# Moving one group of matmuls past a fill at the beginning of each half

## The chip, the cores and the metric

The kernel runs on one core of a Trainium2 chip. The metric is the device time of one execution in microseconds (us), the median of the runs shown.

## The reference

The input `x` (4 sequences of 4096 tokens, 192 channels) first goes through a short causal mixing over 7 taps with softmax weights per head, and the result through a two-layer network whose middle is a gate:

```
w = softmax(weight_gen)                       # over 7 taps, 8 heads
out = einsum('bshk,bskhg->bshg', w, x_unf)    # x_unf: 7 shifted copies of x
h = out @ w_in                                # 192 -> 2048
g = h * clip(h + 3, 0, 6) / 6
return g @ w_out                              # 2048 -> 192
```

All of it is float32 (16384 tokens). The kernel keeps the accuracy by splitting each operand into a high part and the rest (`_hi`, `_lo`).

## The kernel before

The 16384 tokens are worked on in 16 rounds (`PAIRS`) of two halves; a half is 512 tokens (`N`). In a half the 2048 middle channels are cut into 16 tiles of 128, and two tiles make a duo, so that a half has 8 duos and a round 16. Duos are counted by `d`, and `h = d % 8` is the place of a duo in its half.

TensorE (PE) has two kinds of work. A **fill** computes two tiles of `h` into two PSUM banks of `work`: ten matmuls, five passes for the upper 64 rows of the array and five for the lower 64, issued in turn. A duo needs two fills: `fill_first` (lines 708 for the upper rows and 709 for the lower) and `fill_second` (lines 719 and 720). After it, ScalarE (ACT) takes `relu` (line 444), VectorE (DVE) forms the gated product (line 545), ACT rounds it to `g_hi` (line 449), and DVE takes the rest, `g_lo` (line 550). The second kind of work, in `multiply`, takes a finished tile to the output: a tile has two parts (`part`: which 64 rows serve which bank), a part has two groups, and a **group** is four matmuls, two with `g_hi` (line 741) and two with `g_lo` (line 744), that add to two of the four banks of `sums`. The change's title calls such a group a set.

Which groups run behind which fill is written out by hand in `parts_after(d, second_fill)`. With `before = 2d-4`, `recent = 2d-3` and `new = 2d-2` (tile numbers), a stage in the middle of a half is one fill and four groups. At a half's beginning the order differs: behind the second fill of `h = 1` stand two groups, behind the first fill of `h = 2` four, behind the second fill of `h = 2` six, and from there on four each time.

PE's order is held by semaphores. `fill_first` of duo `d` waits (`bank_free`) until `g_lo` of tile `2d-3` is done, since it overwrites that tile's bank. A tile's first group waits for the tile's `g_lo`. The first tile of a half also waits for `out_staged`, bank by bank: at `h = 1` ACT (line 474) and DVE (line 573) empty the four `sums` banks of the half before. `multiply` waits for the `multiply` before it (`turned`), and `fill_second` for its own `fill_first`.

Round 0 and the last round are written out; rounds 1 to 14 are a hardware loop on PE whose body runs from `d = 3` to `d = 18`. So the loop's branch stands right behind the groups of the second fill of `h = 2`, and the first thing behind the branch is `fill_first` of `h = 3`. GpSimd (POOL) mixes the taps for the next round, and SyncE issues the DMAs.

Of the kernel before, what the change touches and what calls it, by code (L numbers as in the profile page):

```python
# [72 lines left out]
TRANSPOSE_PARTS = 2  # L73


def slot(m):

    return (m // TILES) % 2, m % TILES


def in_first_round(q):

    return isinstance(q, int) and q == 0


def bank_of(q, m):

    return (m if in_first_round(q) and m < 2 * TRANSPOSE_DUO else m + 2) % BANKS


def parts_after_transposes(d, second_fill):

    return {(6, 0): [(10, 0)], (6, 1): [(10, 1), (11, 0)], (7, 0): [(11, 1)], (7, 1): [(12, 0)]}[d, second_fill]


def parts_after(d, second_fill):

    h = d % HALF_DUOS
    before, recent, new = 2 * d - 4, 2 * d - 3, 2 * d - 2
    if second_fill:  # L100
        return {1: [(recent, 1)], 2: [(before, 1), (recent, 1), (new, 0)]}.get(h, [(recent, 1), (new, 0)])
    return {2: [(before, 0), (recent, 0)]}.get(h, [(before, 1), (recent, 0)])


def turns_before(q, d, second_fill):

    ended = (d > HALF_DUOS + 1) + (d > DUOS + 1)
    transposes = 0 if in_first_round(q) and d < TRANSPOSE_DUO else TRANSPOSE_PARTS
    return 1 + 2 * (DUOS - 1) * q + 2 * (d - FIRST_DUO) + second_fill - ended + transposes


def skipped(m, last):

    return last and m >= ROUND


def tiles_done(q, m):

    return ROUND * q + m + 1


def duos_filled(q, d):

    return tiles_done(q, 2 * d + 1) // 2


def inputs_split(q, half):

    return 3 * (2 * q + half + 1)
# [7 lines left out]
def attended(q, half):  # L137

    return 2 * q + half
# [35 lines left out]
def block_b(t, half, odd, upper):  # L175


    cols = t.xt_b[upper * DB:(upper + 1) * DB, half, :].rearrange("p (i o c) -> p i o c", o=2, c=P)
    return cols[:, :, odd, :]
# [474 lines left out]
def tensor_program(nc, pe, t, s):  # L654
# [28 lines left out]
    def products(q, m, r):  # L683

        half, j = slot(m)
        bank = t.work[bank_of(q, m)]
        rows = ROWS[r]
        cols = slice(j * P, (j + 1) * P)
        hi_b = bank.rearrange("p (i o c) -> p i o c", o=2, c=P)[:, :, r, :]
        return [(bank[:], t.w_in[rows, 0, 0, cols], t.xt_a[rows, half, 0, :]),  # L690
                (bank[:], t.w_in[rows, 0, 0, cols], t.xt_a[rows, half, 1, :]),
                (bank[:], t.w_in[rows, 1, 0, cols], t.xt_a[rows, half, 0, :]),
                (bank[:], t.w_in[rows, 0, 1, cols], t.xt_b[rows, half, :]),
                (hi_b, t.w_in[rows, 1, 1, cols], block_b(t, half, r, r))]

    def bank_free(q, m, last=False):

        if not skipped(m, last):
            pe.wait_ge(s.g_lo_ready, tiles_done(q, m))

    def fill_first(q, d, last=False):

        if skipped(2 * d, last):
            return
        if d % HALF_DUOS == 0:
            pe.wait_ge(s.xt_lo_ready, inputs_split(q, d // HALF_DUOS))
        for i, (upper, lower) in enumerate(zip(products(q, 2 * d, 0), products(q, 2 * d + 1, 1))):
            nc.tensor.matmul(*upper, start=(i == 0), stop=False)  # L708
            ins = nc.tensor.matmul(*lower, start=(i == 0), stop=False)  # L709
        ins.then_inc(s.filled_first, 1)  # L710

    def fill_second(q, d, last=False):

        if skipped(2 * d, last):
            return
        pe.wait_ge(s.filled_first, duos_filled(q, d))
        both = list(zip(products(q, 2 * d + 1, 0), products(q, 2 * d, 1)))
        for i, (upper, lower) in enumerate(both):
            ins_upper = nc.tensor.matmul(*upper, start=False, stop=(i == len(both) - 1))  # L719
            ins_lower = nc.tensor.matmul(*lower, start=False, stop=(i == len(both) - 1))  # L720
        ins_upper.then_inc(s.filled[1], 1)
        ins_lower.then_inc(s.filled[0], 1)

    def multiply(q, tiles, odd_first, turns, first=False, by_sets=False):


        if turns is not None:
            pe.wait_ge(s.turned, turns)
        order = [(m, part, group) for m, part in tiles for group in range(2)]
        if by_sets:  # L730
            order = sorted(order, key=lambda o: o[2])
        for i, (m, part, group) in enumerate(order):
            j = slot(m)[1]
            if part == 0 and group == 0:
                pe.wait_ge(s.g_lo_ready, tiles_done(q, m))
            sets = [(n, ROWS[(n + odd_first) % 2]) for n in (2 * group, 2 * group + 1)]
            last_part = j == TILES - 1 and part == 1
            for n, rows in sets:
                if j == 0 and part == 0 and not first:
                    pe.wait_ge(s.out_staged, GT * 2 * q + GT * (m // TILES - 1) + n + 1)  # L740
                nc.tensor.matmul(t.sums[n][:, 0:2 * D], t.g_hi[rows, m % G_SLOTS, n * P:(n + 1) * P],  # L741
                                 t.w_out[rows, j, :], start=(j == 0 and part == 0), stop=False)
            for n, rows in sets:
                ins = nc.tensor.matmul(t.sums[n][:, D:2 * D], t.g_lo[rows, m % G_SLOTS, n * P:(n + 1) * P],  # L744
                                       t.w_out[rows, j, 0:D], start=False, stop=last_part)
            if last_part:
                ins.then_inc(s.sums_ready, 1)
            elif i == len(order) - 1:
                ins.then_inc(s.turned, 1)

    def duo(q, d, last=False):
        bank_free(q, 2 * d - 3, last)
        fill_first(q, d, last)
        starts = d % HALF_DUOS == FIRST_DUO
        multiply(q, parts_after(d, 0), 1, None if starts else turns_before(q, d, 0), by_sets=starts)
        fill_second(q, d, last)
        multiply(q, parts_after(d, 1), 0, turns_before(q, d, 1))

    def first_fill(d):

        waits = [(s.xt_hi_ready, 1), (s.w_in_lo, 1), (s.xt_lo_ready, 1), (s.xt_lo_ready, 3), None]
        passes = [0, 2, 1, 3, 4]
        both = list(zip(products(0, 2 * d, 0), products(0, 2 * d + 1, 1)))
        for i, wait in zip(passes, waits):
            if wait is not None and d == 0:
                pe.wait_ge(*wait)
            nc.tensor.matmul(*both[i][0], start=(i == 0), stop=False)
            ins = nc.tensor.matmul(*both[i][1], start=(i == 0), stop=False)  # L768
        ins.then_inc(s.filled_first, 1)

    pe.wait_ge(s.ident_ready, 1)
# [4 lines left out]
    for k in range(K):  # L776
        pe.wait_ge(s.tap_ready, k + 1)
        transpose_tap(k)
    first_fill(0)
    fill_second(0, 0)  # L780
    first_fill(1)
    fill_second(0, 1)
    pe.wait_ge(s.w_out_lo, 1)
    multiply(0, [(0, 0)], 1, None, first=True)
    multiply(0, [(1, 0)], 1, 1)
    pe.wait_ge(s.w_in_lo, 2)
    bank_free(0, 1)
    fill_first(0, FIRST_DUO)
    fill_second(0, FIRST_DUO)
    multiply(0, parts_after(FIRST_DUO, 1), 0, 2)  # L790

    for d in range(FIRST_DUO + 1, FIRST_DUO + 1 + DUOS):
        for g in range(1, GROUPS):
            if slot(2 * d)[1] == g * EARLY and d < HALF_DUOS:
                pe.wait_ge(s.w_in_lo, g + 1)
            if d == 2 * g + 1:
                pe.wait_ge(s.w_out_lo, g + 1)
        if d == TRANSPOSE_DUO:
            bank_free(0, 2 * d - 3)
            pe.wait_ge(s.attn_ready, attended(0, 1))  # L800
            transpose_half(0)
            multiply(0, parts_after(d, 0), 1, turns_before(0, d, 0) - TRANSPOSE_PARTS)
            transpose_half(1)
            multiply(0, [(2 * d - 3, 1)], 0, turns_before(0, d, 1) - TRANSPOSE_PARTS)
        if d in (TRANSPOSE_DUO, TRANSPOSE_DUO + 1):
            if d == TRANSPOSE_DUO:
                bank_free(0, 2 * d - 1)
            else:
                pe.wait_ge(s.xt_lo_ready, inputs_split(0, 1))
            fill_first(0, d)  # L810
            multiply(0, parts_after_transposes(d, 0), 1, turns_before(0, d, 0))
            fill_second(0, d)
            multiply(0, parts_after_transposes(d, 1), 0, turns_before(0, d, 1))
        else:
            duo(0, d)
# [3 lines left out]
    for d in range(FIRST_DUO + 1, DUOS + 2):  # L819
        duo(PAIRS - 1, d, last=True)  # L820
# [138 lines left out]
```

## Time and profile before

| what | value |
|---|---|
| median of 3 runs | 1167.03 us (1166.53 to 1169.72) |
| the profiled execution's own time | 1167.52 us |
| its span from first to last instruction | 1165.7 us |
| mean granted TensorE clock | 0.996 of full speed |
| PE busy | 1148.3 us (99%) |
| weight loads (PEld) busy | 1137.2 us (98%) |
| DVE / ACT / POOL busy | 788.0 / 665.2 / 784.6 us |
| group of costliest matmuls (line 741) | 661.0 us busy, 2.0 us idle before |

An engine's busy time is the time in which at least one of its instructions ran. In rows of the timeline the first number is the start in us from the beginning of the span, the second the length, then come engine, line, operation, output and input tile, shapes, and "x" the number of instructions put into one row; a bracket at the end gives the engine's idle time before the row and what ended it. The row by stretches gives the stretch, its length, the busy time of PE, PEld, DVE, ACT and POOL with their numbers of instructions, the granted TensorE clock, the share of the DMA engines' time, and GB/s.

### The profile page before, as it was taken

Reading aid. Unit: us, or ns where it says so; the run is one execution under the profiler, and the core shown is the slowest. Engines: PE = TensorE matmul, PEld = TensorE weight load, DVE = VectorE, ACT = ScalarE, POOL = GpSimd, SP = SyncE. Lnnn points to the kernel's source line nnn. Section 1 sums busy time; section 2 is a strip of 40 time slices with the busy share of each in tenths; the row PEclk is TensorE's granted clock in tenths of the full one; section 3 lists DMA queues with packets and bytes.
Section 4 is the critical chain, followed back from the end, with each engine's and each line's share of the span. In section 5 each row is a group of like instructions: output and inputs, shape, how many; then the busy total and the mean of one; then the engine's idle time right before and its main releaser. Section 6 shows DMA issues by size and latency. Waiting matters only on the chain.

```text
span 1165.7 us, 33881 instructions
## 1 busy us (share of the span) xinstructions
PE 1148.3 (99%) x13504; PEld 1137.2 (98%) x13504; DVE 788.0 (68%) x1419; ACT 665.2 (57%) x1273; POOL 784.6 (67%) x530
## 2 busy tenths in 40 slices
PE   7899999999999999999999999999999999999997
PEld 5899999999999999999999999999999999999997
DVE  6976666667757677666676766667676676666664
ACT  3555555655656555555655656556556555565554
POOL 5985977678675787757777576786757877576000
PEclk9999999999999999999999999999999999999999
DMA  9013031311303132031311213122031310211100
GB/s 234 12 42 98 29 83 27 96 41 46 76 14 96 41 83 53 23 73 41 96 41 41 69 27 96 41 57 71 22 82 41 89 48 25 62 41 41 42 15 15
DMA packets 57833, 65.97 MB, mean 57 GB/s; under 512 B 8399, under 2 KB 50895, under 8 KB 55883
## 3 DMA queue, kind: packets, MB, share of 16 engines
q1 hardware_dynamic: 57803, 65.55, 21.7%
q8 instruction: 21, 0.34, 0.1%
q14 instruction: 9, 0.07, 0.0%
HBM read 41.14 MB, written 24.38 MB: 56 GB/s over the span
## 4 chain that ended last, share of the span: by engine, by line
PE 95%; DVE 2%; DMA 2%; SPq 1%; ACT 0%; issue 0%; DVEq 0%; ACTq 0%
PE sums L741 44%; PE work L708 13%; PE work L719 13%; PE work L720 12%; PE work L709 12%; DMA w_out_raw<-moe_w_out_dram 2%; PE sums L744 1%; DVE w_out L615 1%; DVE g_lo L550 1%; DVE work L545 0%; ACT g_hi L449 0%; SPq L279 0%; DVE w_in L609 0%; SPq L271 0%; SPq L277 0%
## 5 line engine op out<-in xcount | busy, mean ns | idle before, releaser
L741 PE MATMUL sums<-w_out,g_hi 64*128 64x384 f32 x4096 | 661.0, 352 | 2.0 <-DVE g_lo L550 1.5
L744 PE MATMUL sums<-w_out,g_lo 64*128 64x192 f32 x4096 | 612.9, 248 | 1.1 <-issue 1.1
L741 PEld LDWEIGHTS sums<-w_out,g_hi 64*128 64x128 f32 x4096 | 553.0, 184 | 6.3 <-issue 2.7
L744 PEld LDWEIGHTS sums<-w_out,g_lo 64*128 64x128 f32 x4096 | 558.4, 187 | 0.0
L545 DVE SCALAR_TENSOR_TENSOR work<-relu,work 128x512 f32<-128x512 f32 x512 | 331.2, 692 | 312.7 <-ACT relu L444 310.7
L444 ACT ACTIVATE relu<-work 128x512 f32<-128x512 f32 x512 | 279.3, 601 | 330.6 <-PE work L720 330.1
L449 ACT CAST g_hi<-work 128x512 fp32r<-128x512 f32 x512 | 300.8, 588 | 81.3 <-DVE work L545 78.8
L550 DVE TENSOR_TENSOR g_lo<-work,g_hi 128x512 fp32r<-128x512 f32 x512 | 330.1, 687 | 14.4
L252 POOL TENSOR_TENSOR pool_acc<-pool_acc,pool_prod 128x768 f32<-128x768 f32 x155 | 286.6, 1849 | 0.0
L250 POOL TENSOR_TENSOR pool_prod<-x_in,w_soft 128x768 f32<-128x768 f32 x150 | 232.8, 1552 | 0.2
L708 PE MATMUL work<-xt_a,w_in 64*128 64x512 f32 x762 | 226.4, 403 | 3.7 <-DVE g_lo L550 2.2
L719 PE MATMUL work<-xt_a,w_in 64*128 64x512 f32 x768 | 229.4, 404 | 0.2
L720 PE MATMUL work<-xt_a,w_in 64*128 64x512 f32 x768 | 229.6, 404 | 0.0
L709 PE MATMUL work<-xt_a,w_in 64*128 64x512 f32 x762 | 226.6, 403 | 0.0
L387 POOL TENSOR_TENSOR xt_a<-stage,xt_a 128x512 fp32r<-128x512 f32 x30 | 38.6, 1288 | 186.6 <-ACT xt_b L455 186.6
L720 PE MATMUL work<-xt_b,w_in 64*128 64x512 f32 (+1 forms) x512 | 130.4, 333 | 0.0
L719 PE MATMUL work<-xt_b,w_in 64*128 64x512 f32 (+1 forms) x512 | 130.3, 333 | 0.0
L709 PE MATMUL work<-xt_b,w_in 64*128 64x512 f32 x508 | 129.0, 333 | 0.0
L708 PE MATMUL work<-xt_b,w_in 64*128 64x512 f32 x508 | 129.0, 333 | 0.0
L708 PEld LDWEIGHTS work<-xt_a,w_in 64*128 64x128 f32 x762 | 121.9, 185 | 4.5 <-DVE g_lo L550 2.4
L719 PEld LDWEIGHTS work<-xt_a,w_in 64*128 64x128 f32 x768 | 123.6, 186 | 1.9 <-PE work L768 1.0
L720 PEld LDWEIGHTS work<-xt_a,w_in 64*128 64x128 f32 x768 | 123.6, 186 | 0.3
(61 smaller groups left out, 1006.2 us busy)
## 6 DMA issues: line engine op xcount, KB each, us to landing
x_in<-x_dram SPq DMA_DIRECT2D x60, 336.0 KB, 5.7
turned_dram<-stage SPq DMA_DIRECT2D x30, 384.0 KB, 2.4
out_dram<-x_first SPq DMA_DIRECT2D x120, 96.0 KB, 1.8
stage<-turned_dram SPq DMA_DIRECT2D x120, 64.0 KB, 1.9
stage<-turned_dram SPq DMA_DIRECT2D x120, 32.0 KB, 1.8
w_raw<-weight_gen_dram SPq DMA_DIRECT2D x60, 56.0 KB, 5.3
w_out_raw<-moe_w_out_dram SPq DMA_DIRECT2D x1, 1152.0 KB, 18.4
x_first<-x_dram SPq DMA_DIRECT2D x2, 384.0 KB, 5.4
```

The source lines that it names most:

```text
L250: eng.tensor_tensor(prod[k % 3], x_tap(x, half, k), w_tap(t, half, k), ALU.mult).then_inc(step, 1)
L252: eng.tensor_tensor(acc, acc, prod[(k - 1) % 3], ALU.add).then_inc(step, 1)
L444: nc.scalar.activation(t.relu[:, m % 2, :], t.work[bank_of(q, m)][:], ACT.Relu, bias=3.0).then_inc(s.relu_ready, 1)
L449: nc.scalar.copy(t.g_hi[:, m % G_SLOTS, :], t.work[bank_of(q, m)][:]).then_inc(s.g_hi_ready, 1)
L545: nc.vector.scalar_tensor_tensor(bank[:], t.relu[:, m % 2, :], 6.0, bank[:], ALU.min, ALU.mult).then_inc(s.gated, 1)
L550: nc.vector.tensor_tensor(t.g_lo[:, m % G_SLOTS, :], t.work[bank_of(q, m)][:], f32(t.g_hi[:, m % G_SLOTS, :]), ALU.subtract).then_inc(s.g_ ...
L708: nc.tensor.matmul(*upper, start=(i == 0), stop=False)
L709: ins = nc.tensor.matmul(*lower, start=(i == 0), stop=False)
L719: ins_upper = nc.tensor.matmul(*upper, start=False, stop=(i == len(both) - 1))
L720: ins_lower = nc.tensor.matmul(*lower, start=False, stop=(i == len(both) - 1))
L741: nc.tensor.matmul(t.sums[n][:, 0:2 * D], t.g_hi[rows, m % G_SLOTS, n * P:(n + 1) * P], t.w_out[rows, j, :], start=(j == 0 and part == 0), ...
L744: ins = nc.tensor.matmul(t.sums[n][:, D:2 * D], t.g_lo[rows, m % G_SLOTS, n * P:(n + 1) * P], t.w_out[rows, j, 0:D], start=False, stop=las ...
```

## The change

At a half's beginning one group changes its place. Of tile `new` at `h = 2` (tile 2 of the half), part 0, both groups stood behind the second fill of `h = 2`; now the first group stays there and the second comes behind the first fill of `h = 3`. Of part 1 of the same tile both groups stood behind the first fill of `h = 3`; now the second of them comes behind the second fill of `h = 3`. The stages at `h = 2` second fill, `h = 3` first fill and `h = 3` second fill so have 5, 4 and 5 groups, where they had 6, 4 and 4. `multiply` takes a written-out list of (tile, part, group) for that. The order behind the first fill of `h = 2`, which a sort made before, is now written out and is the same.

```diff
+def both(m, part):
+    return [(m, part, 0), (m, part, 1)]
...
     if second_fill:
-        return {1: [(recent, 1)], 2: [(before, 1), (recent, 1), (new, 0)]}.get(h, [(recent, 1), (new, 0)])
-    return {2: [(before, 0), (recent, 0)]}.get(h, [(before, 1), (recent, 0)])
+        parts = {1: both(recent, 1),
+                 2: both(before, 1) + both(recent, 1) + [(new, 0, 0)],
+                 3: [(before, 1, 1)] + both(recent, 1) + both(new, 0)}
+        return parts.get(h, both(recent, 1) + both(new, 0))
+    parts = {2: [(before, 0, 0), (recent, 0, 0), (before, 0, 1), (recent, 0, 1)],
+             3: [(before, 0, 1), (before, 1, 0)] + both(recent, 0)}
+    return parts.get(h, both(before, 1) + both(recent, 0))
...
-    def multiply(q, tiles, odd_first, turns, first=False, by_sets=False):
+    def multiply(q, order, odd_first, turns, first=False):
         if turns is not None:
             pe.wait_ge(s.turned, turns)
-        order = [(m, part, group) for m, part in tiles for group in range(2)]
-        if by_sets:
-            order = sorted(order, key=lambda o: o[2])
         for i, (m, part, group) in enumerate(order):
```

On PE's queue, the end of the written-out round 0 and the entry into the loop: the last rows behind the second fill of `h = 2`, the branch, and the first row of `fill_first` of `h = 3`. Before, with six groups (a group is two rows, one of `g_hi` and one of `g_lo`; the first two groups are left out here):

```order
L741 MATMUL sums<-w_out,g_hi 128x384 x2
L744 MATMUL sums<-w_out,g_lo 128x192 x2
L741 MATMUL sums<-w_out,g_hi 128x384 x2
L744 MATMUL sums<-w_out,g_lo 128x192 x2
L741 MATMUL sums<-w_out,g_hi 128x384 x2
L744 MATMUL sums<-w_out,g_lo 128x192 x2
L741 MATMUL sums<-w_out,g_hi 128x384 x2
L744 MATMUL sums<-w_out,g_lo 128x192 x2
L816 UNCONDITIONAL_BRANCH
L816 BRANCH_PREFETCH_HINT
L816 ISA
L708 MATMUL work<-xt_a,w_in 128x512
```

In the changed kernel the same place, again without the first two groups:

```order
L749 MATMUL sums<-w_out,g_hi 128x384 x2
L752 MATMUL sums<-w_out,g_lo 128x192 x2
L749 MATMUL sums<-w_out,g_hi 128x384 x2
L752 MATMUL sums<-w_out,g_lo 128x192 x2
L749 MATMUL sums<-w_out,g_hi 128x384 x2
L752 MATMUL sums<-w_out,g_lo 128x192 x2
L824 UNCONDITIONAL_BRANCH
L824 BRANCH_PREFETCH_HINT
L824 ISA
L719 MATMUL work<-xt_a,w_in 128x512
```

One group (four matmuls) fewer stands ahead of the branch and of the fill (lines 741, 744 and 708 are now 749, 752 and 719).

On PE's queue, inside the loop, the place behind the second fill of `h = 3`, up to the first fill of `h = 4`. Before:

```order
L720 MATMUL work<-xt_b,w_in 128x2x128
L728 REGISTER_ALU
L741 MATMUL sums<-w_out,g_hi 128x384 x2
L744 MATMUL sums<-w_out,g_lo 128x192 x2
L741 MATMUL sums<-w_out,g_hi 128x384 x2
L744 MATMUL sums<-w_out,g_lo 128x192 x2
L735 REGISTER_ALU
L741 MATMUL sums<-w_out,g_hi 128x384 x2
L744 MATMUL sums<-w_out,g_lo 128x192 x2
L741 MATMUL sums<-w_out,g_hi 128x384 x2
L744 MATMUL sums<-w_out,g_lo 128x192 x2
L699 REGISTER_ALU
```

In the changed kernel:

```order
L731 MATMUL work<-xt_b,w_in 128x2x128
L739 REGISTER_ALU
L749 MATMUL sums<-w_out,g_hi 128x384 x2
L752 MATMUL sums<-w_out,g_lo 128x192 x2
L749 MATMUL sums<-w_out,g_hi 128x384 x2
L752 MATMUL sums<-w_out,g_lo 128x192 x2
L749 MATMUL sums<-w_out,g_hi 128x384 x2
L752 MATMUL sums<-w_out,g_lo 128x192 x2
L743 REGISTER_ALU
L749 MATMUL sums<-w_out,g_hi 128x384 x2
L752 MATMUL sums<-w_out,g_lo 128x192 x2
```

The group that left the first place is here, and it stands ahead of the register operation (line 735, now 743) that prepares the wait for the new tile's `g_lo`. Nothing else differs on any engine: the number of instructions and of waits is the same.

## Rows read from the trace of the kernel before

**Rows 1.** The page's first part: the span and each engine's busy time.

```profile
span 1165.7 us, 33881 instructions
PE 1148.3 (99%) x13504; PEld 1137.2 (98%) x13504; DVE 788.0 (68%) x1419; ACT 665.2 (57%) x1273; POOL 784.6 (67%) x530
```

**Rows 2.** Busy times by stretches: the start, and most of the rounds.

```profile
0.00:52.50 52.50, 41.97 (x476) 35.32 (x478) 42.30 (x52) 24.69 (x41) 37.47 (x26) 0.93 0.56 137
...
75.00:1050.00 975.00, 975.00 (x11492) 975.00 (x11490) 660.11 (x1213) 567.72 (x1090) 702.97 (x476) 1.00 0.22 57
```

**Rows 3.** PE's waits from 52.5 us on: total, times, longest.

```profile
PE work L708 <- DVE g_lo L550: 2.2, 1, 2.2
PE sums L744 <- issue: 1.1, 1, 1.1
PE sums L741 <- PE sums L744: 0.3, 2, 0.2
```

**Rows 4.** Timeline of PE at a half's beginning: the stages' first rows, three passes.

```profile
136.21 0.42 PE L720 MATMUL work<-xt_a,w_in 64*128 64x512 f32 x1
136.30 0.42 PE L719 MATMUL work<-xt_a,w_in 64*128 64x512 f32 x1
...
137.83 0.42 PE L709 MATMUL work<-xt_a,w_in 64*128 64x512 f32 x1
...
140.04 0.42 PE L720 MATMUL work<-xt_a,w_in 64*128 64x512 f32 x1
...
140.30 0.39 PE L720 MATMUL work<-xt_a,w_in 64*128 64x512 f32 x1
...
140.54 0.39 PE L720 MATMUL work<-xt_a,w_in 64*128 64x512 f32 x1
...
142.83 0.42 PE L709 MATMUL work<-xt_a,w_in 64*128 64x512 f32 x1
...
145.03 0.42 PE L720 MATMUL work<-xt_a,w_in 64*128 64x512 f32 x1
...
147.24 0.42 PE L709 MATMUL work<-xt_a,w_in 64*128 64x512 f32 x1
```

**Rows 5.** Timeline of DVE at the same half's beginning.

```profile
138.21 1.15 DVE L573 SCALAR_TENSOR_TENSOR x_first<-sums,x_first 128x192 f32<-128x192 f32 x4 [0.65 <-ACT x_first L474]
...
140.72 1.29 DVE L550 TENSOR_TENSOR g_lo<-work,g_hi 128x512 fp32r<-128x512 f32 x2
...
143.42 1.29 DVE L550 TENSOR_TENSOR g_lo<-work,g_hi 128x512 fp32r<-128x512 f32 x2
147.06 1.29 DVE L545 SCALAR_TENSOR_TENSOR work<-relu,work 128x512 f32<-128x512 f32 x2 [2.35 <-ACT relu L444]
```

**Rows 6.** Timeline of DVE, then of PE, at the first half's beginning.

```profile
31.80 1.29 DVE L550 TENSOR_TENSOR g_lo<-work,g_hi 128x512 fp32r<-128x512 f32 x2
...
32.55 0.45 PE L741 MATMUL sums<-w_out,g_hi 64*128 64x384 f32 x2 [0.70 <-DVE g_lo L550]
...
33.24 0.47 PE L708 MATMUL work<-xt_a,w_in 64*128 64x512 f32 x1
```

**Rows 7.** Timeline of PE in round 0, before and after its second half begins.

```profile
61.36 0.41 PE L719 MATMUL work<-xt_a,w_in 64*128 64x512 f32 x1
61.37 0.41 PE L720 MATMUL work<-xt_a,w_in 64*128 64x512 f32 x1
...
63.53 0.41 PE L708 MATMUL work<-xt_a,w_in 64*128 64x512 f32 x1
...
69.49 0.41 PE L720 MATMUL work<-xt_a,w_in 64*128 64x512 f32 x1
...
69.59 0.41 PE L719 MATMUL work<-xt_a,w_in 64*128 64x512 f32 x1
```

**Rows 8.** Timeline of PE behind the loop's exit.

```profile
1098.67 0.25 PE L744 MATMUL sums<-w_out,g_lo 64*128 64x192 f32 x1 [1.07 <-issue]
```

More of the change, by code:

```diff
@@ L88, in bank_of @@
     return (m if in_first_round(q) and m < 2 * TRANSPOSE_DUO else m + 2) % BANKS
+def both(m, part):
+    return [(m, part, 0), (m, part, 1)]
 def parts_after_transposes(d, second_fill):
-    return {(6, 0): [(10, 0)], (6, 1): [(10, 1), (11, 0)], (7, 0): [(11, 1)], (7, 1): [(12, 0)]}[d, second_fill]
+    return {(6, 0): both(10, 0), (6, 1): both(10, 1) + both(11, 0), (7, 0): both(11, 1),
+            (7, 1): both(12, 0)}[d, second_fill]
 def parts_after(d, second_fill):
@@ L716, in fill_second @@
         pe.wait_ge(s.filled_first, duos_filled(q, d))
[L717 to L720, printed above, removed]
+        passes = list(zip(products(q, 2 * d + 1, 0), products(q, 2 * d, 1)))
+        for i, (upper, lower) in enumerate(passes):
+            ins_upper = nc.tensor.matmul(*upper, start=False, stop=(i == len(passes) - 1))
+            ins_lower = nc.tensor.matmul(*lower, start=False, stop=(i == len(passes) - 1))
         ins_upper.then_inc(s.filled[1], 1)
         ins_lower.then_inc(s.filled[0], 1)
-    def multiply(q, tiles, odd_first, turns, first=False, by_sets=False):
+    def multiply(q, order, odd_first, turns, first=False):
         if turns is not None:
             pe.wait_ge(s.turned, turns)
-        order = [(m, part, group) for m, part in tiles for group in range(2)]
-        if by_sets:
-            order = sorted(order, key=lambda o: o[2])
         for i, (m, part, group) in enumerate(order):
@@ L754, in duo @@
         starts = d % HALF_DUOS == FIRST_DUO
-        multiply(q, parts_after(d, 0), 1, None if starts else turns_before(q, d, 0), by_sets=starts)
+        multiply(q, parts_after(d, 0), 1, None if starts else turns_before(q, d, 0))
         fill_second(q, d, last)
@@ L762, in first_fill @@
         passes = [0, 2, 1, 3, 4]
-        both = list(zip(products(0, 2 * d, 0), products(0, 2 * d + 1, 1)))
+        pairs = list(zip(products(0, 2 * d, 0), products(0, 2 * d + 1, 1)))
         for i, wait in zip(passes, waits):
@@ L766, in first_fill @@
                 pe.wait_ge(*wait)
-            nc.tensor.matmul(*both[i][0], start=(i == 0), stop=False)
-            ins = nc.tensor.matmul(*both[i][1], start=(i == 0), stop=False)
+            nc.tensor.matmul(*pairs[i][0], start=(i == 0), stop=False)
+            ins = nc.tensor.matmul(*pairs[i][1], start=(i == 0), stop=False)
         ins.then_inc(s.filled_first, 1)
@@ L783, in tensor_program @@
     pe.wait_ge(s.w_out_lo, 1)
-    multiply(0, [(0, 0)], 1, None, first=True)
-    multiply(0, [(1, 0)], 1, 1)
+    multiply(0, both(0, 0), 1, None, first=True)
+    multiply(0, both(1, 0), 1, 1)
     pe.wait_ge(s.w_in_lo, 2)
@@ L803, in tensor_program @@
             transpose_half(1)
-            multiply(0, [(2 * d - 3, 1)], 0, turns_before(0, d, 1) - TRANSPOSE_PARTS)
+            multiply(0, both(2 * d - 3, 1), 0, turns_before(0, d, 1) - TRANSPOSE_PARTS)
         if d in (TRANSPOSE_DUO, TRANSPOSE_DUO + 1):
```

## The prediction

> **What bounds the kernel now.** I read the busy times first, then the busy times by stretches, then PE's waits, and last the timeline of one half's beginning. The reader should see in the busy times that PE is busy for 1148.3 of 1165.7 us while no other engine passes 788.0 [rows 1]. Since a busy PE need not be a PE that is held up by nothing, the stretches matter more: from 75 to 1050 us PE is busy for 975.00 of 975.00 us at full clock, with DVE at 660, and nearly all idle time lies in the first 52.5 us (52.50 less 41.97 is 10.5 us) [rows 2]. From 52.5 us to the end PE's waits come to 2.2 + 1.1 + 0.3 us, each at one or two places [rows 3]. So in the 30 or so half beginnings behind the start there is no PE wait that a change of order could shorten.
>
> The timeline of a half's beginning says how PE's time is made up. The first rows of the stages stand at 136.21 (second fill of h = 1, two groups), 137.83 (first of h = 2, four), 140.04 (second of h = 2, six), 142.83 (first of h = 3, four), 145.03 (second of h = 3, four) and 147.24 [rows 4]. The stages last 1.62, 2.21 and 2.79 us with 2, 4 and 6 groups: each two groups add 0.59 and 0.58. A group thus costs 0.29 us and a fill 1.04, and nothing is left over that would belong to a stage with many or few groups.
>
> **The change, part by part.**
>
> *The moved group.* There are 32 half beginnings (16 rounds of two). In each, one group of 0.29 us leaves the stage at 140.04 and, with the shift of one group of part 1 behind it, the stage at 145.03 gets one more. Before, the three stages take 2.79 + 2.20 + 2.21 = 7.20 us. After, 1.04 + 5 x 0.29 = 2.50, then 2.20, then 2.50: 7.20 us. By the steps of 0.59 and 0.58 this linearity is good to 0.01 us, or 0.3 us over 32.
>
> *The fill that now comes earlier.* `fill_first` of h = 3 starts 0.29 us earlier, at 142.54 in place of 142.83 [rows 4]. It waits for `g_lo` of tile 3 of the half. That is the second instruction of the row at 140.72, done at 140.72 + 1.29 = 142.01 [rows 5]. The margin falls from 0.82 to 0.53 us and stays positive; DVE's row depends on the fills of h = 1 and on emptying `sums` (138.21, 1.15 us), none of which the change moves. Were the margin gone, only the part by which `g_lo` came later would count, once per half.
>
> *The waits inside the stages.* The first group of tile 2 stays the fifth behind its fill, so its wait is where it was. Tile 4's first group now is the fourth behind the second fill of h = 3, not the third: with that fill 0.29 us earlier and one group more ahead, it stands at the same time as before, long after its `g_lo`, which ended by 143.42 + 1.29 = 144.71 even for tile 5 [rows 5]. Behind these waits only PE's own queue stands. The ACT and DVE work on tiles 6 and 7 starts up to 0.29 us earlier, since DVE waited 2.35 us there [rows 5]; its results meet a PE that isn't waiting for them. I cost all this at nothing; PE's own matmuls cover it.
>
> *The same banks twice in a row.* Behind the first fill of h = 3 group 0 of tile 2 now is followed by group 0 of tile 3, so two groups in succession add to the same two `sums` banks. No row shows that. The nearest are the passes of a fill, which add to one bank in succession: 0.24 us apart (140.30 and 140.54) [rows 4], against 512 columns at 2.4 GHz, 0.213 us: 0.03 over. A group is 384 + 192 columns per row half, 0.24 us, and takes 0.29: 0.05 over for two matmuls, or 0.025 each, with the banks changing. Same bank or other bank costs alike, so I take nothing. The bounds are 0 and 0.03 x 32 = 1.0 us.
>
> *The start.* In the first half PE waits 0.70 us for tile 2's `g_lo`, starts two groups at 32.55 and the fill at 33.24 [rows 6]. Now one group runs there. The fill waits for tile 3's `g_lo`, done at 31.80 + 1.29 = 33.09 [rows 6], and the first group had started 0.1 us behind its own release (half of 1.29 us behind 31.80); so the fill starts near 33.2, a gain of up to 0.05 us, and the group runs later, 0.29 us. Both end in the 2.2 us in which PE waits for DVE before the fill at about 52 us [rows 3], because DVE's work there is fed by ACT and by loads. Cost: nothing; without that cover, 0.3 us.
>
> *The loop.* The branch stands right behind the moved group's old place. In the 975 us without idle time lie 13 jumps back [rows 2], covered by the six groups (1.75 us) between the last fill and the branch; five (1.46 us) remain. Only leaving the loop shows a hole, 1.07 us "issue" [rows 8]: what follows the branch isn't there yet. One group fewer ahead of the exit and one more behind it may move this hole or shrink it: bounds 0 and 1.07 us of gain, and I take 0.
>
> The sum against the profiled execution's 1167.52 us is 0, with bounds of -1.07 and of +0.3 + 0.3 + 1.0 = +1.6. That execution lies 0.5 above the median of 1167.03, and the median is what is measured: **1167.0 us**.
>
> **The rivals.**
>
> *Faster: the two row halves fall into step.* A stage of four groups doesn't always take 2.21 us. In round 0 it takes 63.53 - 61.36 = 2.17 [rows 7]; there the upper half's fill (L719) leads the lower's (L720) by 0.01 to 0.02 us. At the second half's beginning this turns over: the lower leads by 0.10 (69.49 and 69.59) [rows 7], later by 0.09 (136.21 and 136.30) [rows 4], and a stage then takes 2.21. The five stages from 136.21 to 147.24, with 20 groups in all, take 11.03 us or 2.206 for one of four groups [rows 4], 0.036 more than 2.17. If the new order undid the lag, the 1020 us from 75 us to the loop's end would fall by 0.036 / 2.206: an estimate of 16.6 us, giving 1150.4. Against it: the turn comes with the first groups of h = 2, which wait bank by bank for DVE's four instructions (138.21, 0.29 us apart) [rows 5], and their order is unchanged. From the third fill on nothing in the change waits for one row half alone. The Trainium skill ("TensorE: Matmul & The Clock Gate", section "Part 3: Packing small matmuls — row/col tiling") says that matmuls start and end strictly in program order. By that rule there could be no such lag and this rival would have no chance. The trace differs: line 720 starts 0.09 us ahead of line 719 [rows 4], though 719 is written first, and the measurement decides. I give it 6 in 100.
>
> *Slower: the loop's jump back comes uncovered.* If five groups ahead of the branch were too few, or the loop's code, which now begins one group earlier, lay badly for its loading, each of the 13 jumps back would show what the exit shows: 13 x 1.07 = 13.9 us [rows 8], giving 1181.4. It decides from 0.27 us per jump (3.5 us in all). Against it: five groups still give 1.46 us of cover, more than the 1.07 us of the hole. The Trainium skill ("Runtime: NRT & Kernel Launch", section "Instruction fetch mechanics") says that a taken branch whose target isn't among the code at hand waits for a load. By that rule every jump back would pay, and the sum would be 1181.4. The trace doesn't agree so far: the 13 jumps back show no idle time [rows 2], and only the exit, which isn't taken, does. 4 in 100.
>
> *Slower by a wait for `g_lo` at h = 3.* It needs tile 3's `g_lo` to come 0.53 us later than now, and 0.11 us more in every half, to count as 3.5 us: 1171 or more. Nothing that feeds it moves. 2 in 100.
>
> *Faster otherwise*, by over 3.5 us: there are only about 3.6 us of waits behind the start in all [rows 3]. 2 in 100.
>
> **How the numbers follow.** A measurement of this kernel tells about 0.3% (3.5 us) from no change. The forecast, no change within that, has 0.86; faster has 0.06 + 0.02 = 0.08, slower 0.04 + 0.02 = 0.06. The likeliest case spans 1167.0 - 1.1 to 1167.0 + 1.6 by its costs, and the runs shown scatter from 1166.53 to 1169.72. With both, 1164.8 to 1169.8 holds nearly all of that case, and some 8 in 10 of all; the rivals on either side stay outside.
>
> **What would show it.** Right: between 75 and 1050 us PE is busy without a gap; stages of 2.50, 2.20 and 2.50 us at h = 2 and 3; the fill of h = 3 about 0.5 us behind tile 3's `g_lo`; the lower half still leading by 0.09. Wrong: stages of 2.17 us through the loop; an "issue" hole once per round at about 70 us' distance; a PE wait for `g_lo` at line 719 (the old 708) in every half.

## The result and the profile after

The changed kernel takes **1150.79 us** (median of 4 runs, 1149.8 to 1152.36), the kernel before on the same chip 1167.52 (median of 4, 1166.53 to 1169.72). The ratio is **0.9853**, with a 95% interval of 0.9838 to 0.9867: faster by 1.5%, far outside the forecast of no change. The profiled execution's span is 1149.2 us, 16.5 less than before.

Page of the changed kernel, first part, which answers to [rows 1]:

```profile
span 1149.2 us, 33881 instructions
PE 1129.2 (98%) x13504; PEld 1114.5 (97%) x13504; DVE 786.9 (68%) x1419; ACT 665.2 (58%) x1273; POOL 784.3 (68%) x530
```

Busy times by stretches of the changed kernel, the second row of [rows 2]:

```profile
75.00:1050.00 975.00, 975.00 (x11674) 971.30 (x11672) 670.69 (x1235) 576.47 (x1108) 717.30 (x485) 1.00 0.22 58
```

PE's waits in the changed kernel from 52.5 us on, the largest, as in [rows 3]:

```profile
PE sums L752 <- issue: 1.2, 1, 1.2
```

The reader is to see that no wait has gone: the hole of [rows 3] is there, and the 2.2 us for `g_lo` now end before 52.5 us and are counted there. PE has the same 13504 matmuls as before, it was busy for all of the 975 us and still is, at full clock both times, and yet it is busy for 19.1 us less in all. In the same 975 us it now gets through 11674 instructions, not 11492: 1.6% more. So a PE that is "busy" without a gap worked at two different paces.

The timeline of PE in the changed kernel shows the pace. These are the first rows of the stages at a half's beginning (lines 720 and 731 are the lower row half, 719 and 730 the upper), in one stage the third pass too, and last the same stage as at 101.77, 28 halves on:

```profile
101.77 0.41 PE L720 MATMUL work<-xt_a,w_in 64*128 64x512 f32 x1
...
134.91 0.41 PE L731 MATMUL work<-xt_a,w_in 64*128 64x512 f32 x1
...
136.51 0.41 PE L720 MATMUL work<-xt_a,w_in 64*128 64x512 f32 x1
...
136.64 0.41 PE L719 MATMUL work<-xt_a,w_in 64*128 64x512 f32 x1
...
138.68 0.41 PE L731 MATMUL work<-xt_a,w_in 64*128 64x512 f32 x1
...
139.16 0.39 PE L731 MATMUL work<-xt_a,w_in 64*128 64x512 f32 x1
...
141.13 0.41 PE L720 MATMUL work<-xt_a,w_in 64*128 64x512 f32 x1
...
143.30 0.41 PE L731 MATMUL work<-xt_a,w_in 64*128 64x512 f32 x1
...
145.75 0.41 PE L720 MATMUL work<-xt_a,w_in 64*128 64x512 f32 x1
...
147.92 0.41 PE L731 MATMUL work<-xt_a,w_in 64*128 64x512 f32 x1
...
1075.19 0.41 PE L720 MATMUL work<-xt_a,w_in 64*128 64x512 f32 x1
```

The stages of 2, 4, 5, 4, 5, 4 groups last 1.60, 2.17, 2.45, 2.17, 2.45, 2.17 us. Before, a stage of two took 1.62 and one of four 2.21 [rows 4]. Two things follow at once. The three stages with the moved group take 7.07 us in place of 7.20, and the stages that the change doesn't touch, as the one from 145.75 on, are shorter too. And the **lag** between the row halves is still there: the lower leads by 0.13 us (136.51 and 136.64), more than the 0.09 of before [rows 4]. So it isn't the lag that makes a stage long. The fill already shows the difference: its third pass comes 0.48 us behind its first (138.68, 139.16), where it was 0.50 (140.04, 140.54) [rows 4].

I call the two paces **short** (2.17 us for a stage of four) and **long** (2.21). The timeline of the kernel before shows where it turned long, behind round 0's first stage of six that has no wait in it (the 69.49 of [rows 7]), and the first rows of one and the same stage in two halves 28 apart:

```profile
72.23 0.41 PE L709 MATMUL work<-xt_a,w_in 64*128 64x512 f32 x1
...
74.42 0.42 PE L720 MATMUL work<-xt_a,w_in 64*128 64x512 f32 x1
...
76.63 0.42 PE L709 MATMUL work<-xt_a,w_in 64*128 64x512 f32 x1
...
102.53 0.42 PE L709 MATMUL work<-xt_a,w_in 64*128 64x512 f32 x1
...
1091.03 0.42 PE L709 MATMUL work<-xt_a,w_in 64*128 64x512 f32 x1
```

Up to 69.49 those of its stages of four that no wait disturbs take 2.17, the six 2.74, the next four 2.19 and from then on 2.21. The 28 halves from 102.53 to 1091.03 take 988.50 us, 35.30 each. In the changed kernel the same place stands at 101.77 and at 1075.19: 973.42 us, 34.76 or 34.77 each. The half is 0.54 us shorter, or 0.034 for each of its 16 stages. That is 15.08 of the 16.5 us. The rest is 0.76 ahead (0.29 of it before the six at 69.49) and 0.66 behind the 28 halves. None of the 0.66 lies ahead of the hole at the loop's exit, which comes 7.64 us behind their end before (1098.67 [rows 8]) and 7.71 here (1082.90); it lies behind the exit.

### The profile page after: what moved, and what is told of

The parts are those of the page before. It is cut to its first block, busy times and chain, and to the rows that moved or that the text cites. A ratio compares the mean times of both kernels' runs of the same rounds, so it can differ in the third digit from the quotient of the medians.

```text
span 1149.2 us, 33881 instructions
## 1 busy us (share of the span) xinstructions
PE 1129.2 (98%) x13504; PEld 1114.5 (97%) x13504; DVE 786.9 (68%) x1419; ACT 665.2 (58%) x1273; POOL 784.3 (68%) x530
## 4 chain that ended last, share of the span: by engine, by line
PE 95%; POOL 2%; DVE 2%; DMA 0%; ACT 0%; issue 0%; SPq 0%; DVEq 0%; POOLq 0%; ACTq 0%
PE sums L749 47%; PE work L719 15%; PE work L730 14%; PE work L731 9%; PE work L720 8%; PE sums L752 2%; POOL pool_prod L261 1%; POOL pool_acc L263 1%; DVE stage L644 1%; DMA x_first<-x_dram 0%; DVE g_lo L561 0%; POOL pool_acc L254 0%; DVE w_out L626 0%; DVE work L556 0%; ACT g_hi L460 0%
## 5 line engine op out<-in xcount | busy, mean ns | idle before, releaser
L749 PE MATMUL sums<-w_out,g_hi 64*128 64x384 f32 x4096 | 684.8, 351 | 3.7 <-DVE g_lo L561 3.3
L752 PE MATMUL sums<-w_out,g_lo 64*128 64x192 f32 x4096 | 635.8, 247 | 1.2 <-issue 1.2
L749 PEld LDWEIGHTS sums<-w_out,g_hi 64*128 64x128 f32 x4096 | 593.8, 184 | 8.5 <-DVE g_lo L561 4.8
L752 PEld LDWEIGHTS sums<-w_out,g_lo 64*128 64x128 f32 x4096 | 591.7, 187 | 0.0
L719 PE MATMUL work<-xt_a,w_in 64*128 64x512 f32 x762 | 221.8, 397 | 3.4 <-DVE g_lo L561 2.3
L730 PE MATMUL work<-xt_a,w_in 64*128 64x512 f32 x768 | 224.2, 398 | 0.2
L731 PE MATMUL work<-xt_a,w_in 64*128 64x512 f32 x768 | 224.2, 398 | 0.0
L720 PE MATMUL work<-xt_a,w_in 64*128 64x512 f32 x762 | 221.8, 397 | 0.0
L731 PE MATMUL work<-xt_b,w_in 64*128 64x512 f32 (+1 forms) x512 | 128.3, 330 | 0.0
L730 PE MATMUL work<-xt_b,w_in 64*128 64x512 f32 (+1 forms) x512 | 128.3, 330 | 0.0
L719 PE MATMUL work<-xt_b,w_in 64*128 64x512 f32 x508 | 127.2, 330 | 0.0
L720 PE MATMUL work<-xt_b,w_in 64*128 64x512 f32 x508 | 127.2, 330 | 0.0
```

## The experiments

The count theory: what sets the pace is the number of groups in the stages before. Its rivals: the lag between the row halves, and the order of the `sums` banks (with 5, 4, 5 the stages at the moved group begin and end with other banks than with 6, 4, 4). The table has the one time (or median) of each kernel and, from the first rows of the same stage 28 halves apart, the time of a half, which is free of the 2 us or so by which the start differs from execution to execution (the changed kernel's stage at 101.77 begins at 103.87 in its second profile, `after_again`).

| kernel | groups, second/first/second fill of `h` = 2, 3 | us | one half, us |
|---|---|---|---|
| before | 6, 4, 4 | 1167.52 | 35.30 |
| changed | 5, 4, 5 | 1150.79 | 34.77 |
| `e1` | 5, 4, 5, other order inside | 1153.39 | 34.77 |
| `e2` | 6, 4, 4, other order inside | 1168.03 | 35.31 |
| `e3` | 6, 4, 4, waits for two banks at once | 1167.35 | 35.31 |
| `e4` | 7, 4, 3 | 1169.57 | 35.23 |
| `e5` | 6, 4, 5, and 5, 2 behind later second fills | 1155.08 | 34.87 |
| `e6` | 5, 4, 5, and 5, 3 behind later second fills | 1161.26 | 35.07 |
| `e7` | 5, 2, 5, and more fives and twos | 1149.55 | 34.69 |

`e1` to `e4` ran on one occasion, where the kernel before took 1166.82 us (once); `e5` to `e7` and the changed kernel a second time on another, with 1167.21 before (median of 7). `e1` to `e6` have one time each, so that a difference of 1 or 2 us between totals says little; the pace is read inside each trace.

**The counts of the change, another order of banks (`e1_545_group0_first`).** Each stage moved by the change begins with group 0 (against the changed kernel):

```diff
-                 3: [(before, 1, 1)] + both(recent, 1) + both(new, 0)}
+                 3: [(recent, 1, 0), (before, 1, 1), (new, 0, 0), (recent, 1, 1), (new, 0, 1)]}
...
-             3: [(before, 0, 1), (before, 1, 0)] + both(recent, 0)}
+             3: [(before, 1, 0), (before, 0, 1)] + both(recent, 0)}
```

> Counts 5, 4, 5 as in the change, but each of these stages begins with group 0 and groups 0 and 1 alternate as far as they can. Count theory (the number of groups in the stages sets the cadence of a fill with four groups, 2.17 or 2.21 us): 2.17 us per stage through the loop, about 1151 us. Bank order theory (what matters is that a stage begins with group 1, that is with other banks of the sums): 2.21 us, about 1167 us.

1153.39 us, of which some 2 us lie in the start (its stage at the place of 69.20 begins at 71.06). Timeline of PE, a half's beginning, lower half:

```profile
453.49 0.41 PE L731 MATMUL work<-xt_a,w_in 64*128 64x512 f32 x1
...
455.95 0.41 PE L720 MATMUL work<-xt_a,w_in 64*128 64x512 f32 x1
...
458.12 0.41 PE L731 MATMUL work<-xt_a,w_in 64*128 64x512 f32 x1
...
460.57 0.41 PE L720 MATMUL work<-xt_a,w_in 64*128 64x512 f32 x1
```

2.46, 2.17, 2.45: short, as in the changed kernel. The order of the banks isn't what the gain hangs on.

**The counts of before, the order of banks turned (`e2_644_group1_first`).** The six now end in group 0 and the next stages begin with group 1 (against the changed kernel):

```diff
-                 2: both(before, 1) + both(recent, 1) + [(new, 0, 0)],
-                 3: [(before, 1, 1)] + both(recent, 1) + both(new, 0)}
+                 2: both(before, 1) + [(recent, 1, 1), (new, 0, 0), (new, 0, 1), (recent, 1, 0)],
+                 3: [(recent, 1, 1), (recent, 1, 0)] + both(new, 0)}
...
-             3: [(before, 0, 1), (before, 1, 0)] + both(recent, 0)}
+             3: [(before, 1, 1), (before, 1, 0)] + both(recent, 0)}
```

> Counts 6, 4, 4 as before, but the stage of six ends with group 0 and the two behind it begin with group 1, as in the change. Count theory: 2.21 us per stage, about 1167 us. Bank order theory: 2.17 us, about 1151 us.

1168.03 us. Timeline of PE behind a six, both row halves:

```profile
460.96 0.42 PE L720 MATMUL work<-xt_a,w_in 64*128 64x512 f32 x1
461.00 0.42 PE L719 MATMUL work<-xt_a,w_in 64*128 64x512 f32 x1
...
463.17 0.42 PE L731 MATMUL work<-xt_a,w_in 64*128 64x512 f32 x1
...
465.37 0.42 PE L720 MATMUL work<-xt_a,w_in 64*128 64x512 f32 x1
```

Long (2.21, 2.20), with a lag of only 0.04 us. That speaks against the banks and against the lag.

**The lag made smaller (`e3_644_common_wait`).** The kernel before, but a group's second bank is waited for together with its first, so that both row halves begin a half at once:

```diff
-                if j == 0 and part == 0 and not first:
-                    pe.wait_ge(s.out_staged, GT * 2 * q + GT * (m // TILES - 1) + n + 1)
+                if j == 0 and part == 0 and not first and n % 2 == 0:
+                    pe.wait_ge(s.out_staged, GT * 2 * q + GT * (m // TILES - 1) + n + 2)
```

> The kernel before, but at a half's beginning the two banks of a group wait together for the emptied sums, so that the upper row half isn't held up behind the lower. Lag theory (the rival of the prediction: the lower half's lead of 0.09 us makes the stages long): no lead, 2.17 us per stage, about 1151 us, or some 2 us more for the common wait. Count theory: the lead is gone or smaller, yet stages take 2.21 us behind the first stage of six, 1167 to 1170 us.

1167.35 us, and a half of 35.31: long. Timeline of PE late in the loop (the first three rows), then behind its exit, up to the last half's six:

```profile
1081.03 0.42 PE L720 MATMUL work<-xt_a,w_in 64*128 64x512 f32 x1
1081.03 0.42 PE L719 MATMUL work<-xt_a,w_in 64*128 64x512 f32 x1
...
1083.23 0.42 PE L709 MATMUL work<-xt_a,w_in 64*128 64x512 f32 x1
...
1121.40 0.41 PE L720 MATMUL work<-xt_a,w_in 64*128 64x512 f32 x1
1121.46 0.41 PE L719 MATMUL work<-xt_a,w_in 64*128 64x512 f32 x1
...
1123.57 0.41 PE L709 MATMUL work<-xt_a,w_in 64*128 64x512 f32 x1
...
1129.71 0.41 PE L720 MATMUL work<-xt_a,w_in 64*128 64x512 f32 x1
1129.74 0.41 PE L719 MATMUL work<-xt_a,w_in 64*128 64x512 f32 x1
...
1132.45 0.41 PE L709 MATMUL work<-xt_a,w_in 64*128 64x512 f32 x1
1132.52 0.42 PE L708 MATMUL work<-xt_a,w_in 64*128 64x512 f32 x1
...
1134.65 0.42 PE L720 MATMUL work<-xt_a,w_in 64*128 64x512 f32 x1
```

One trace holds the whole case. Late in the loop the two row halves begin a fill together (1081.03 twice) and a stage of four still takes 2.20: long without a lag. Behind the hole at the exit the kernel runs short (1121.40 to 1123.57 is 2.17) with a lag of 0.06. Then the six begins at 1129.71, with a lag of 0.03, and the next stage takes 2.20 (1132.45 to 1134.65), with a lag of 0.07. The lag is about the same in short and in long; the pace turned at the six. The lag theory, which was the prediction's rival, falls.

**Seven and three (`e4_743`).** One group more in the long stage, one fewer two stages later (against the changed kernel):

```diff
-                 2: both(before, 1) + both(recent, 1) + [(new, 0, 0)],
-                 3: [(before, 1, 1)] + both(recent, 1) + both(new, 0)}
+                 2: both(before, 1) + both(recent, 1) + both(new, 0) + [(new + 1, 0, 0)],
+                 3: [(recent, 1, 1)] + both(new, 0)}
...
-             3: [(before, 0, 1), (before, 1, 0)] + both(recent, 0)}
+             3: both(before, 1) + [(recent, 0, 1), (recent, 1, 0)]}
```

> Counts 7, 4, 3: the first group of the half's tile 3 goes one stage ahead. If an odd number of groups brings the short cadence: 2.17 us behind the stage of seven, about 1151 us. If more than five groups in a stage bring the long cadence: 2.21 us behind the stage of seven, and then, by whether the stage of three undoes it, 1151 or 1167 us. Lag theory: the lead stays, 1167 us.

1169.57 us. Timeline of PE from a seven on, upper half, and behind the loop's exit, both halves:

```profile
459.03 0.42 PE L730 MATMUL work<-xt_a,w_in 64*128 64x512 f32 x1
...
462.11 0.42 PE L719 MATMUL work<-xt_a,w_in 64*128 64x512 f32 x1
...
464.29 0.41 PE L730 MATMUL work<-xt_a,w_in 64*128 64x512 f32 x1
...
466.18 0.41 PE L719 MATMUL work<-xt_a,w_in 64*128 64x512 f32 x1
...
468.37 0.42 PE L730 MATMUL work<-xt_a,w_in 64*128 64x512 f32 x1
...
470.57 0.42 PE L719 MATMUL work<-xt_a,w_in 64*128 64x512 f32 x1
...
1108.26 0.41 PE L720 MATMUL work<-xt_a,w_in 64*128 64x512 f32 x1
1108.32 0.42 PE L719 MATMUL work<-xt_a,w_in 64*128 64x512 f32 x1
...
1116.96 0.41 PE L720 MATMUL work<-xt_a,w_in 64*128 64x512 f32 x1
...
1117.15 0.42 PE L719 MATMUL work<-xt_a,w_in 64*128 64x512 f32 x1
```

It isn't the longest stage that harms. The seven of the upper half takes 3.08 and the four behind it 2.18: the seven turned long into short. (The lower half doesn't show this: its seven takes 3.04 there, near the 3.03 of short, 2.17 + 3 x 0.285, so it had turned already in the stage ahead, which holds the waits for the emptied `sums` and takes 2.25.) Behind the three (1.89) come 2.19 and 2.20, long, in both halves: the three turned it back, so a half gains 0.07 us and no more. (The total isn't lower, since the kernel comes 1.8 us later to the stage from which the halves are counted, at 104.30, and its end behind them is 2.3 us longer.) The last four rows show that each row half has its pace by itself. In four stages the lower takes 8.70 us (2.17 each) and the upper 8.83 (2.21 each), and the lag grows from 0.06 to 0.19. This has an end that the rows no longer show: once the lag is 0.29 (from 1123.48 on) the lower half takes 2.20 too, with no six or three near. Behind their exits `e2` and the kernel before do the same, the latter with the upper half in front: the faster half stays 0.28 to 0.32 us ahead.

**The six left in its place, a five behind it (`e5_6552`).** From here on a list gives the groups behind the fills of `h` = 2 to 9 (8 and 9 are the next half's 0 and 1), from round 0's second half on (the code that deals the groups out by these lists is left out here):

```diff
+BEHIND_FIRST = [4, 4, 4, 4, 4, 4, 4, 4]
+BEHIND_SECOND = [6, 5, 5, 2, 4, 4, 4, 2]
...
```

> From round 0's second half on, the stages behind the second fills have 6, 5, 5, 2, 4, 4, 4, 2 groups, those behind the first fills 4 each: the stage of six is back at its old place, and two stages of five follow it. Count theory (a stage of six brings the long cadence, a stage of five the short one, stages of two and four keep what they find): long only from the six to the first five, short for the rest; within 2 us of the changed kernel, 1150 to 1153 us. If the gain of the change lies in taking the stage of six away at this place, or in the earlier fill of h = 3: 1167 us.

1155.08 us, 12.1 below the kernel before and 3.2 above the changed one on the same occasion (1151.92). Timeline of PE from the six on, lower half (lines 746 and 757):

```profile
453.45 0.41 PE L757 MATMUL work<-xt_a,w_in 64*128 64x512 f32 x1
...
456.21 0.41 PE L746 MATMUL work<-xt_a,w_in 64*128 64x512 f32 x1
...
458.40 0.42 PE L757 MATMUL work<-xt_a,w_in 64*128 64x512 f32 x1
...
460.90 0.42 PE L746 MATMUL work<-xt_a,w_in 64*128 64x512 f32 x1
```

The six (2.76) is followed by a four of 2.19, then by the five of 2.50, where a five in short takes 2.45. This kernel keeps the six of the kernel before and still gets most of the gain: what costs is not the six but the pace it leaves behind, which the five takes back. 1155.08 is 2.1 above the range expected: the half is 0.10 us longer than in the changed kernel, 0.06 of it because the four and the first five run long (0.018 and 0.045), and over 31 halves that is 3.1 us, which I hadn't counted in.

**Fives and a three (`e6_555_3`).** `e5`'s kernel with one other line:

```diff
-BEHIND_SECOND = [6, 5, 5, 2, 4, 4, 4, 2]
+BEHIND_SECOND = [5, 5, 5, 3, 4, 4, 4, 2]
```

> Behind the second fills 5, 5, 5, 3, 4, 4, 4, 2 groups: as the change, with a stage of three at h = 5 that the stage of five at h = 4 pays for. Count theory, with a stage of three bringing the long cadence (as the run with 7, 4, 3 showed): 2.17 us per stage up to h = 5, 2.21 us from h = 6 to the next half's first five, some nine stages by 0.033 us by 31 halves: about 9 us over the changed kernel, 1158 to 1161 us. If only the half's beginning matters: 1151 us.

1161.26 us, 0.3 above the upper edge of that. Timeline of PE around the three, lower half:

```profile
467.65 0.41 PE L746 MATMUL work<-xt_a,w_in 64*128 64x512 f32 x1
...
469.81 0.41 PE L757 MATMUL work<-xt_a,w_in 64*128 64x512 f32 x1
...
471.70 0.41 PE L746 MATMUL work<-xt_a,w_in 64*128 64x512 f32 x1
...
473.89 0.42 PE L757 MATMUL work<-xt_a,w_in 64*128 64x512 f32 x1
...
476.10 0.42 PE L746 MATMUL work<-xt_a,w_in 64*128 64x512 f32 x1
```

Behind a five a four of 2.16, then the three (1.89), then fours of 2.19 and 2.21: short up to the three, long from there to the next half's first five. The three does it with no six near.

**As many fives as fit (`e7_many5`).** Does one gain more with fives and twos, between which a four takes 2.16 to 2.17?

```diff
-BEHIND_FIRST = [4, 4, 4, 4, 4, 4, 4, 4]
-BEHIND_SECOND = [5, 5, 5, 3, 4, 4, 4, 2]
+BEHIND_FIRST = [4, 2, 5, 5, 4, 4, 4, 4]
+BEHIND_SECOND = [5, 5, 2, 5, 5, 4, 4, 2]
```

> Behind the first fills 4, 2, 5, 5, 4, 4, 4, 4 groups and behind the second 5, 5, 2, 5, 5, 4, 4, 2: six stages of five in a half where the change has two, and no stage of three or six. Count theory: short cadence throughout; a stage of four behind one of five or two took 2.165 us against 2.173, so 0.05 us a half less, 1.5 us in all: 1148 to 1151 us. If runs of stages that aren't four bring the long cadence: up to 1167 us.

1149.55 us (4 runs, 1148.21 to 1150.73), ratio to before 0.9846 (0.9828 to 0.9863). The half is 0.08 us shorter than in the changed kernel, 2.5 us over 31, and on the same occasion the changed kernel took 1151.92 (below), 2.4 us more, with all four of its times above all four of these. So the pace was short throughout, as forecast. The intervals of the two ratios to the kernel before overlap, though, and on its first occasion the changed kernel took 1150.79: a gain of 0.2% is likely, and not settled by these runs.

**The changed kernel once more (`after_again`)**, with no edit:

> The changed kernel once more, beside the others on the same chip: 1149 to 1153 us, 2.17 us per stage.

1151.92 us (4 runs, 1151.33 to 1152.81), ratio 0.9868 (0.9851 to 0.9884), a half again 34.77 us.

## Why the prediction was wrong, by its steps

*The step that failed* is the one at the end of the first part: from stages of 1.62, 2.21 and 2.79 us it took "a group thus costs 0.29 us and a fill 1.04, and nothing is left over that would belong to a stage with many or few groups". All those stages were measured in the long pace, and within one pace the sum is indeed linear in the groups (in short 1.60, 2.17, 2.45). What was left over did not lie in the stage of six but in the 0.034 us of every stage behind it, and the prices had been fitted to them. So "7.20 us after" was wrong by 0.13 (7.07), and the thirteen other stages of a half, at which the prediction didn't look since the change doesn't touch them, gave the remaining 0.41 of the 0.54 us.

*The rival that came true* in its time and not in its cause is "the two row halves fall into step". Its price, 1150.4 us by taking 2.17 in place of 2.21 [rows 7], is 0.4 from the measurement, because it took over the short pace's price, whatever sets that pace; the hit says nothing for its cause. Its mechanism is refuted by the changed kernel (lag 0.13, short), by `e2` (0.04, long) and by `e3` (0.06 in short, 0.07 and 0.00 in long). It was given 6 in 100 because the lag looked as though it came from the bank-by-bank waits, which don't change. But two things happen at 69.49 in [rows 7], the lag and the first unhindered six. The second wasn't seen as a candidate. The 2.17 of [rows 7] was the warning: a saturated engine with two prices for one stage has no fixed price, and until it is known what chooses between them, "no change" doesn't deserve 86 in 100.

*What held.* PE stays without a gap from 75 to 1050 us. The moved fill waits for nobody. In the timeline of the changed kernel's DVE

```profile
139.43 1.29 DVE L561 TENSOR_TENSOR g_lo<-work,g_hi 128x512 fp32r<-128x512 f32 x2
```

the second `g_lo` is done at 140.72 and the fill starts at 141.13, a margin of 0.41 us (0.53 was forecast; PE comes earlier by the shorter stages). The waits inside the stages cost nothing. Two groups in a row on the same banks cost nothing that shows: the stage that holds them (141.13 to 143.30) lasts 2.17 like the stage of four behind the next five, which has none (145.75 to 147.92). What the start did can't be told: the stage at 69.49 comes 0.29 us earlier (69.20), and starts differ by 2 us from execution to execution. The slower rival's 1181.4 adds its 13.9 us to the one execution's 1167.52; beside the median of 1167.0 it is 1180.9, and nothing hangs on it. The jumps back cost nothing with five groups ahead, and the exit shows one hole as before [rows 8], in the timeline of PE:

```profile
1082.90 0.24 PE L752 MATMUL sums<-w_out,g_lo 64*128 64x192 f32 x1 [1.19 <-issue]
```

1.19 us, not smaller, at one place and at none of the 13 jumps (in the profiles of the experiments the hole is 0.75 to 1.69 us). The rule of the Trainium skill that the prediction set beside it ("Runtime: NRT & Kernel Launch", section "Instruction fetch mechanics") makes a taken branch wait when its target isn't at hand. The trace again shows no such wait in this loop; no run tells whether the target was at hand.

## What to carry to other kernels

An engine that is busy without a gap can still run at two paces: compare instructions done in equal stretches, and the same unchanged stage at several places of the trace, before a price per stage is called fixed. If one stage has two lengths, find the place where it turns and list everything that happens there, and give the change a chance in proportion to how many of these it touches. For this loop (a fill of five passes, then groups of four matmuls on two row halves) 5, 4, 5 groups in place of 6, 4, 4 is worth 1.5%, and a stage of 3 or 6 groups is best kept out or followed by one of 5.

## What the chip showed that was not expected

- Each row half of TensorE ran this stream in one of two paces at full granted clock: a stage of four groups in 2.17 or 2.21 us, the 0.034 us between them spread over fill and groups. In these traces stages of 2 and 4 groups keep the pace they find as long as neither half is 0.3 us ahead, a 6 or a 3 turns short into long, a 5 or a 7 turns long into short (the 7 in the upper half of `e4`), and holes such as the one at the loop's exit can set it anew (so, it seems, can the waits for the emptied `sums`: the lower half of `e4`).
- The row halves keep their paces apart (`e4`: 0.034 us more lag with each stage) up to a lead of some 0.3 us, at which the faster one is held, and start out of the written order: the lower leads by 0.13 us in the changed kernel, though the upper is written first. The rule of strict program order ("TensorE: Matmul & The Clock Gate", section "Part 3: Packing small matmuls — row/col tiling", of the Trainium skill) doesn't hold between them here either.
- What in TensorE makes two paces, and why these counts choose between them, stays open. From 75 to 1050 us PE is busy for all of the 975 us in every run, at full clock and with DMA at 57 or 58 GB/s; weight loads are busy for 975.00 us of them in the kernel before, which is long, and in `e7`, which is short. So none of these tells the two paces apart, and the rule above is what eight orders of one kernel showed, not a law.
